# Bonus sums of a linear attention: from row-wise products on GpSimd and VectorE to one-column matmuls on TensorE

**Trace summary.** The page is one execution under the profiler, slowest core; times in us unless marked ns, Lnnn a source line. Parts: engine busy times, 40 slices in busy tenths (PEclk is TensorE's granted clock), DMA queues, the critical chain, the costliest instruction groups (busy, mean ns, idle before and its releaser), DMA issues.

```text
span 803.7 us, 25258 instructions
## 1 busy us (share of the span) xinstructions
PE 732.8 (91%) x10138; PEld 634.6 (79%) x10139; DVE 479.3 (60%) x842; ACT 300.1 (37%) x575; POOL 360.2 (45%) x393
## 2 busy tenths in 40 slices
PE   6989999999999997999989746999999999999993
PEld 3678788887888886787878614999999999989993
DVE  6997888888888887888875470346263446400000
ACT  4243333243332433242344302444444444444441
POOL 6723241514424154533152253466565556655552
PEclk9899999999999999999999977999999999999998
DMA  8440322404053040512003635244336433111100
GB/s 323 161 140 3 140 94 68 160 13 150 28 212 127 36 160 2 200 60 101 23 2 109 229 116 168 84 136 151 125 108 186 134 118 114 37 39 37 39 27 10
DMA packets 32952, 83.80 MB, mean 104 GB/s; under 512 B 3738, under 2 KB 16325, under 8 KB 31328
## 3 DMA queue, kind: packets, MB, share of 16 engines
q1 hardware_dynamic: 27232, 66.50, 24.1%
q0 software_dynamic: 5632, 15.99, 6.1%
HBM read 68.08 MB, written 15.78 MB: 104 GB/s over the span
## 4 chain that ended last, share of the span: by engine, by line
PE 38%; issue 24%; POOL 17%; DVE 11%; ACT 3%; POOLq 2%; DMA 1%; DVEq 0%; ACTq 0%
PE PH L1123 10%; POOL LNT L440 8%; PE PM L1156 6%; PE PL L1035 6%; POOL out_rows L425 3%; PE PL L1067 3%; POOL RKW L417 2%; DVE NMAX L581 2%; DVE T L532 2%; DVE RKW L525 2%; DVE HE L592 2%; PE PL L1051 2%; PE PH L1314 2%; PE PL L1336 2%; PE PL L1095 1%
## 5 line engine op out<-in xcount | busy, mean ns | idle before, releaser
L1336 PE MATMUL PL<-WB,LNT 128*128 x744 | 137.2, 339 | 2.4 <-POOL LNT L440 2.4
L1314 PE MATMUL PH<-WB,XT 128*128 x558 | 138.1, 400 | 0.9 <-POOL XT L432 0.9
L1123 PE MATMUL PH<-WB,XT 128*128 128x512 f32 x432 | 117.9, 419 | 18.2 <-DVE XT L574 15.4
L1336 PEld LDWEIGHTS PL<-WB,LNT 128*128 128x128 f32 x744 | 128.1, 188 | 2.6 <-issue 2.6
L767 DVE CAST WB<-RAW 128x512 fp32r<-128x512 f32 x84 | 45.7, 558 | 128.1 <-PE PH L1314 82.8
L1314 PEld LDWEIGHTS PH<-WB,XT 128*128 128x128 f32 x558 | 102.4, 188 | 24.1 <-issue 1.2
L440 POOL TENSOR_TENSOR LNT<-HE,LNT 128x512 fp32r<-128x512 f32 x62 | 83.7, 1368 | 69.9 <-ACT HE L992 69.9
L1156 PE MATMUL PM<-WB,LNT 128*128 128x394 f32 x576 | 112.2, 347 | 1.1 <-DVE LNT L604 1.1
L1123 PEld LDWEIGHTS PH<-WB,XT 128*128 128x128 f32 x432 | 80.8, 196 | 40.5 <-DVE XT L574 21.0
L1156 PEld LDWEIGHTS PM<-WB,LNT 128*128 128x128 f32 x576 | 102.9, 188 | 3.1 <-issue 1.3
L525 DVE TENSOR_TENSOR RKW<-RKW,T 112x1024 f32<-112x1024 f32 x60 | 88.0, 1467 | 19.7 <-PE PL L1035 19.6
(11 more groups left out here) (162 smaller groups left out, 1037.8 us busy)
## 6 DMA issues: line engine op xcount, KB each, us to landing
RAW<-in_w SPq DMA_DIRECT2D x32, 768.0 KB, 4.5
RKW<-in_rkw SPq DMA_DIRECT2D x12, 1024.0 KB, 5.3
RAW<-in_rk_rows SPq DMA_DIRECT2D x12, 768.0 KB, 4.3
RKW<-xs POOLq DMA_DIRECT2D x33, 193.0 KB, 2.7
RKW<-in_rkw SPq DMA_DIRECT2D x12, 512.0 KB, 6.3
xs<-A SPq DMA_DIRECT2D x8, 579.0 KB, 5.3
V<-in_v SPq DMA_DIRECT2D x12, 384.0 KB, 6.6
RKW<-in_w_in SPq DMA_DIRECT2D x1, 1536.0 KB, 9.6
```

Source lines behind the costliest of these rows:

```text
L1123: last = nc.tensor.matmul(PH[:, 512 * half:512 * half + 512], XT[m % 2][x][:, k * P:(k + 1) * P], WIN[w][:, k, 512 * half:512 * half + 512 ...
L1314: last = nc.tensor.matmul(PH[:, 512 * half:512 * half + 512], XST[x][:, k * P:(k + 1) * P], WB[:, bass.ds(off + (w * WSZ + k * F + 512 * h ...
L1336: last = nc.tensor.matmul(PL[:, F + 512 * par:F + 512 * par + DM], HRT[x][:, k * P:(k + 1) * P], WB[:, bass.ds(off + ((2 + w) * WSZ + k * ...
```

**Timings so far.**

| what | value |
|---|---|
| median of 3 runs | 811.16 us (808.78 to 811.4) |
| the profiled execution, its span | 805.31 us, 803.7 us |
| mean granted TensorE clock | 0.975 |
| TensorE matmul busy | 732.8 us (91%) |
| VectorE busy | 479.3 us (60%) |
| ScalarE busy | 300.1 us (37%) |
| GpSimd busy | 360.2 us (45%) |
| HBM read | 68.08 MB |

**Task.**

```python
state = np.zeros((B, H, D, D), dtype=np.float32)
for t in range(S):
    kt, vt, rt, wt = (k[:, :, t], v[:, :, t], r[:, :, t], w[:, :, t])
    cur = np.einsum('bhd,bhe->bhde', u[None] * kt, vt)
    y[:, :, t] = np.einsum('bhd,bhde->bhe', rt, state + cur)
    state = wt[:, :, :, None] * state + np.einsum('bhd,bhe->bhde', kt, vt)
...
x = _moe_ref(x=x, **moe_kwargs)
return _moe2_ref(x=x, **moe2_kwargs)
```

**Change tried.** The rows of r and k and their load are gone, and so are u in rows, both GpSimd passes of `product` and VectorE's reduction. GpSimd (VectorE for chunk 0) now multiplies the transposed r and k of a chunk, as loaded, into `Z`. TensorE multiplies each block of Z, as weights, by one column of u, into 8 free columns of each of the two score banks, and VectorE copies them to `C0`. The bonus of chunk g+1 stands ahead of level 2 of chunk g on TensorE; that of chunk 0 ahead of its own level 1, that of chunk 1 after its own level 0 in another bank. `decay` at level 0 also waits until the product has read r and k; level 3 waits until the sums have been copied out.

```diff
@@ buffers
-        RKR = RAW[:, WSZ:WSZ + 4 * DM].rearrange("p (r x) -> p r x", r=2)
-        U = RAW[:, WSZ + 4 * DM:WSZ + 5 * DM]
+        Z = RAW[:, WSZ:WSZ + W]
+        U = sb("U", [P, HP])
...
@@ sync
-            def load_rows(g):
-                sp.dma_start(RKR.rearrange("p r x -> p (r x)"), rk_rows[g, :, :]).then_inc(s["rkr_in"], 16)
...
             load(0)
+            sp.dma_start(U[:, :], u_cols).then_inc(s["u_in"], 16)
             sp.dma_start(WIN_RAW[:, :, :], w_in.rearrange("(k p) f -> p k f", p=P)).then_inc(s["win_in"], 16)
-            load_rows(0)
-            sp.dma_start(U, u_rows).then_inc(s["u_in"], 16)
...
             for g in range(1, NG + 1):
                 if g + 1 < NG:
                     sp.wait_ge(s["kv_done"], g)
                     load(g + 1)
                     load_v(g + 1)
-                if 3 <= g + 2 < NG:
-                    sp.wait_ge(s["c0_ready"], g + 2)
-                    load_rows(g + 2)
...
@@ gpsimd
             def product(g):
-                r, k = RKR[:, :, 0:DM], RKR[:, :, DM:2 * DM]
-                pool.wait_ge(s["rkr_in"], 16 * (g + 1))
-                nc.gpsimd.tensor_tensor(r, r, k, ALU.mult).then_inc(s["z_step"], 1)
-                pool.wait_ge(s["z_step"], g + 1)
-                nc.gpsimd.tensor_tensor(r, r, U.unsqueeze(1).to_broadcast([P, 2, DM]), ALU.mult).then_inc(s["z_ready"], 1)
+                pool.wait_ge(rk_in[g % 2], 16 * (g // 2 + 1))
+                pool.wait_ge(s["c0_done"], g)
+                nc.gpsimd.tensor_tensor(Z, RKW[g % 2][:, 0, :], RKW[g % 2][:, 1, :], ALU.mult).then_inc(s["z_ready"], 1)
...
@@ vector
+            def product(g):
+                dve.wait_ge(rk_in[g % 2], 16 * (g // 2 + 1))
+                nc.vector.tensor_tensor(Z, RKW[g % 2][:, 0, :], RKW[g % 2][:, 1, :], ALU.mult).then_inc(s["z_ready"], 1)
+
             def bonus(g):
-                dve.wait_ge(s["z_ready"], g + 1)
+                dve.wait_ge(s["c0_done"], g + 1)
                 if g >= 1:
                     dve.wait_ge(s["diag_filled"], g)
-                nc.vector.tensor_reduce(C0[:, :].rearrange("p (r h) -> p r h", r=2), RKR[:, :, 0:DM].rearrange("p r (h d) -> p r h d", h=H), AX,
-                                        ALU.add).then_inc(s["c0_ready"], 1)
+                    fence(dve)
+                for hh in range(2):
+                    of = PM[hh][:, 0:2 * HP] if g == 1 else PL[:, 512 * hh + 256:512 * hh + 256 + 2 * HP]
+                    last = nc.vector.tensor_copy(C0[:, 2 * HP * hh:2 * HP * hh + 2 * HP], of)
+                last.then_inc(s["c0_ready"], 1)
...
             def decay(g, l):
...
                     dve.wait_ge(w_chunk_in[g % 2], 16 * (g // 2 + 1))
+                    dve.wait_ge(s["z_ready"], g + 1)
...
-                if 1 <= g < NG - 1:
-                    bonus(g + 1)
                 if g == 1:
                     wout_low(0)
                 if now:
                     decay(g, 2)
                     scores(g, 2)
+                    if 1 <= g < NG - 1:
+                        bonus(g + 1)
                     pyramid(g, 2)
...
@@ tensor, in levels(g, l)
+                if g == 0 and l == 1:
+                    bonus(0, beside_levels)
+                elif g == 0 and l == 2:
+                    pe.wait_ge(s["c0_ready"], 1)
+                elif 1 <= g < NG - 1 and l == 2:
+                    bonus(g + 1, beside_levels)
+                elif 1 <= g < NG - 1 and l == 3:
+                    pe.wait_ge(s["c0_ready"], g + 2)
...
+            def bonus(g, bank):
+                pe.wait_ge(s["z_ready"], g + 1)
+                if g == 0:
+                    pe.wait_ge(s["u_in"], 16)
+                else:
+                    pe.wait_ge(s["c0_ready"], g)
+                for pr in range(2):
+                    for q in range(HP):
+                        for hh, j in ((0, 0), (1, 1), (0, 1), (1, 0)):
+                            b = q * B + 2 * pr + j
+                            at = pr * HP + q
+                            last = nc.tensor.matmul(bank(hh)[cols(j), at:at + 1], Z[rows(hh), b * C:(b + 1) * C], U[rows(hh), q:q + 1],
+                                                    start=True, stop=True)
+                last.then_inc(s["c0_done"], 1)
+
+            def beside_levels(hh):
+                return PL[:, 512 * hh + 256:512 * hh + 512]
...
                 if now:
                     levels(g, 0)
+                if g == 1:
+                    bonus(1, lambda hh: PM[hh])
```

More of the change, by code:

```diff
@@ L35, in view, with build @@
     return bass.AP(tensor=x.tensor, offset=x.offset + at, ap=[list(x.ap[0])] + [list(d) for d in dims])
-def build(nc, rkw, rk_rows, v, u_rows, w_in, g_ln, w_out, w_gate, w1, w2, out):
+def build(nc, rkw, v, u_cols, w_in, g_ln, w_out, w_gate, w1, w2, out):
     f32, f32r, bf16, i32, u32 = mybir.dt.float32, mybir.dt.float32r, mybir.dt.bfloat16, mybir.dt.int32, mybir.dt.uint32
@@ L128, in build @@
         RANK = PM[0][:, 0:2 * E].rearrange("p (i e) -> p i e", i=2)
-        names = ("rk0_in", "rk1_in", "w0_in", "w1_in", "v0_in", "v1_in", "rkr_in", "u_in", "wg_in", "gln_in", "win_in", "wout_in",
+        names = ("rk0_in", "rk1_in", "w0_in", "w1_in", "v0_in", "v1_in", "u_in", "wg_in", "gln_in", "win_in", "wout_in",
                  "consts", "ident_ready", "consts_f", "mask_step", "mask_made", "mask_ready", "win_high", "win_split", "gw_ready",
                  "mean_done", "wc_ready", "wct_done", "wct_copied", "wl_done", "wl_copied", "wout_high", "wl_high", "wout_split",
-                 "z_step", "z_ready", "c0_ready", "a0_zeroed", "diag_filled", "diag_merged",
+                 "z_ready", "c0_done", "c0_ready", "a0_zeroed", "diag_filled", "diag_merged",
                  "lev_done", "lev_copied", "decayed", "t_done", "state_read", "y_done", "y_copied", "kt_done", "kt_copied", "kv_done",
@@ L236, in _ @@
             load_v(1)
-            sp.wait_ge(s["c0_ready"], 1)
-            load_rows(1)
             sp.wait_ge(s["win_split"], 4)
             load(1)
-            sp.wait_ge(s["c0_ready"], 2)
-            load_rows(2)
             for g in range(1, NG + 1):
@@ L260, in _ @@
             sp.wait_ge(s["w2_split"], 1)
-            sp.wait_ge(s["c0_ready"], NG)
+            sp.wait_ge(s["c0_done"], NG)
             sp.wait_ge(s["kv_done"], NG)
@@ L318, in diagonal @@
                                         view(IDJ[:, 0:1], 0, [[0, 2], [0, 2 * HP], [1, C]]),
-                                        view(C0[:, 0:1], 0, [[1, 2], [2, 2 * HP], [0, C]]),
+                                        view(C0[:, 0:1], 0, [[2 * HP, 2], [1, 2 * HP], [0, C]]),
                                         ALU.mult).then_inc(s["diag_filled"], 1)
@@ L361, in _ @@
             nc.gpsimd.tensor_tensor(IDJ[:, :], IDENT[:, 0:C], IDENT[:, C:P], ALU.add).then_inc(s["ident_ready"], 1)
-            pool.wait_ge(s["u_in"], 16)
-            product(0)
             pool.wait_ge(s["ident_ready"], 2)
@@ L649, in route2 @@
                 nc.vector.tensor_copy(POS[c % 2][:, :], POSF[:, :]).then_inc(s["pos_ready"], 1)
+            product(0)
             for g in range(NG + 2):
@@ L665, in _ @@
                     scores(g, 1)
+                    if g == 0:
+                        bonus(0)
                     pyramid(g, 1)
@@ L680, in _ @@
                     scores(g, 2)
+                    if 1 <= g < NG - 1:
+                        bonus(g + 1)
                     pyramid(g, 2)
                 if g == 0:
-                    bonus(0)
                     win_low(1)
@@ L1072, in k_transposed @@
             def k_transposed(g):
+                if g == 0:
+                    pe.wait_ge(s["c0_ready"], 2)
                 for pr in range(2):
@@ L1378 @@
         "v": by_rows(v).reshape(NG, P, 2 * DM),
-        "rk_rows": np.concatenate([by_rows(r), by_rows(k)], axis=3).reshape(NG, P, 4 * DM),
-        "u_rows": np.broadcast_to(u.reshape(1, DM), (P, DM)),
+        "u_cols": np.pad(u.reshape(HP, 2, D).transpose(1, 2, 0), ((0, 0), (0, P // 2 - D), (0, 0))).reshape(P, HP),
         "w_in": moe_w_in,
```

**Estimate beforehand.** The prediction took TensorE to bound the attention stage. Nine chunks at 6.3 us (57 us), a loss of 2 in chunk 1 and a gain of about 4 in the first chunk made +55: 866 us, range 845 to 884.

**Outcome.** Change in run time: +8.1%.

The changed kernel takes 875.22 us (median of 4 runs, 874.9 to 877.11); the kernel before, beside it, 811.28 us (808.78 to 812.44). The ratio is 1.0809, 95% interval 1.0768 to 1.085: 64 us slower, inside the forecast range and 9 us above its point. The mean granted TensorE clock fell from 0.975 to 0.922.

A forecast was written before the change was run, and what follows sets the result against it.

The forecast's parts named there:

- The chain that makes TensorE wait: Attention stage, bonus ahead of level 2: load lands 5.3 us after issue, product 2.64, bonus 1.0; level 2 starts 5.2 us later.
- The clock: TensorE after each such wait: a lowered granted clock, up to 2.9 us of lost work, taken as 1.8 us.
- What comes back: VectorE sums (0.94 us a chunk) and one GpSimd pass removed: 0.7 us a chunk given back.
- Nine chunks at 6.3 us: Loss a chunk of 5.2 + 1.8 - 0.7 = 6.3 us, for nine chunks 57 us.
- Chunk 1: Chunk 1 has other TensorE work at the place of the wait and loses 2 us.
- The first chunk: The first chunk, freed of GpSimd passes beside VectorE, gains about 4 us.
- The rival: Set against the wait when experiments began: the loss is 64 added matmul records a chunk, score-bank copies, two hand-overs; no chance given.

**Why the prediction was right.**

It forecast 866 us (845 to 884) and slower by a chance of 0.95; 875.22 us was measured against 811.28.

The main cause is the place of the new matmuls in TensorE's order. The bonus of the next chunk stood ahead of level 2, but its input is the GpSimd product of r and k that are loaded only once the state products before have freed their buffer. TensorE sat idle for 43.2 us in ten chunks, at most 4.6 us at a time, and in the chunk whose timeline is shown (load issued at 256.23 us) the clock granted after the wait was 0.56 for 7.2 us. With the same work one level later TensorE waits for no product at all, and the kernel took 808.31 us, 0.5% less than the kernel before (interval 0.1 to 0.8%).

That the forecast of each chunk came out nearly right in sum is in part luck: the clock's share was too small, the other terms were too large, and the errors cancel in part. By the times at which the load of r and k is issued, chunks 2 to 9 took 279.17 us in the kernel before, 331.76 in the changed kernel, 278.15 with the bonus one level later and 307.34 with the wait filled by matmuls, which keeps the wait but not the lowered clock (first and last load, in this order, one profiled execution of each):

```profile
82.55 0.33 SPq L193 DMA_DIRECT2D RKW<-in_rkw  x1
361.72 0.34 SPq L193 DMA_DIRECT2D RKW<-in_rkw  x1
...
91.31 0.33 SPq L190 DMA_DIRECT2D RKW<-in_rkw  x1
423.07 0.34 SPq L190 DMA_DIRECT2D RKW<-in_rkw  x1
...
86.06 0.33 SPq L190 DMA_DIRECT2D RKW<-in_rkw  x1
364.21 0.34 SPq L190 DMA_DIRECT2D RKW<-in_rkw  x1
...
88.03 0.33 SPq L190 DMA_DIRECT2D RKW<-in_rkw  x1
395.37 0.34 SPq L190 DMA_DIRECT2D RKW<-in_rkw  x1
```

The measured column is worked out from these four sums, an eighth of each difference: filled less later for the wait, changed less filled for the clock, later less before for the last term.

| us a chunk | forecast | measured |
|---|---|---|
| wait for the product | 4.2 | 3.65 |
| lowered clock after it | 1.8 | 3.05 |
| bonus matmuls less VectorE's relief | 1.0 - 0.7 | -0.13 |
| sum | 6.3 | 6.57 |

Point by point:

- **The chain that makes TensorE wait: right.** The forecast was load issue, 5.3 us to landing, one GpSimd pass of 2.64 us, and 1.0 us for the bonus, so level 2 starts 5.2 us later. In the chunk shown it was 5.05, 2.34 and 1.03, and level 2 started 4.97 us later. With the wait filled by matmuls the kernel took 850.71 us (846.89 to 855.37), against 808.31 with the bonus one level later: the wait alone costs some 42 us by these medians, 35 us by the two profiled executions.
- **The clock: right in kind, too small.** The forecast took 1.8 us a chunk. Between levels 2 and 3 of the chunk shown the same matmuls took 2.94 us more, close to the upper bound of 2.9 that the first chunk of before had given. Filling the wait with matmuls returned some 24 us, 3.05 a chunk over chunks 2 to 9. The Trainium skill, "TensorE: Matmul & The Clock Gate", section "HAM oscillation — how this bites in real kernels", tells of a kernel whose wait for a transfer recurs with each tile, so that each tile starts at the lower clock. By that, filling the wait should return time although the data come no sooner, and the run agrees: the granted clock after the filled wait was 1.00 and 850.71 us were measured instead of 875.22.
- **What comes back: small, as forecast.** The forecast gave back 0.7 us a chunk for VectorE's relief. In the chunk shown, level 3 to the next load took 0.65 us less. TensorE's waits for the split of x fell from 15.4 to 0.5 us, and with the bonus one level later to 1.5. But that kernel was hardly faster than before: TensorE's waits for VectorE's routing rose there from 6.5 to 13.2 us, where a small comparison of the routing, 0.18 us at the median before, took 1.76 beside a GpSimd pass. This is read from the trace; no run took it apart.
- **Nine chunks at 6.3 us: right.** Chunks 2 to 9 lost 6.6 us each; chunk 10, up to its state products, lost 7.1. Together 60 us, forecast 57.
- **Chunk 1: missed.** The forecast was a loss of 2 us, because other TensorE work stands there ahead of the bonus. The trace gives 46.51 us from this load to the next instead of 37.92, a loss of 8.6. The wait was 2.79 us. Behind it the granted clock stayed at 1.00 for 2 us, was 0.53 from 56.2 to 63.4 us, and 0.53 again from 67.4 to 77.6, behind a wait of 2.52 us for VectorE; the kernel before waited 2.63 us at that place and had 0.56 only from 60.4 to 64.3. The forecast gave this chunk no clock term at all. But the new wait is not shown to be what lowers the clock here. With the bonus one level later it is gone, and the granted clock was still 0.55 from 54.5 to 58.3 us and 0.54 from 62.3 to 72.4; the chunk took 40.99 us. With the wait filled it took 44.60, at a clock of 0.54 from 46.0 to 53.0 us, ahead of the bonus. How much of this chunk's loss the change causes stays open.
- **The first chunk: missed.** It was to gain 4 us, since GpSimd's passes no longer run beside VectorE. The load of chunk 1 was issued 1.2 us earlier (26.18 instead of 27.36), but that of chunk 2 came 0.2 us later (44.80 instead of 44.63). The three other kernels, which are the same up to there, issued it at 43.43, 44.65 and 45.07 us: a gain of 4 us shows in none of them. The bonus of chunks 0 and 1 adds 1.26 and 1.09 us to TensorE there. No run took this apart.

The rival, that the added matmuls, copies and hand-overs are the loss, is refuted: leaving out 31 of 32 products with the wait kept returned only 8.5 us (866.77), and keeping all of them without the wait cost nothing against the kernel before, what VectorE's relief returned being counted in.

**What to carry to other kernels.**

Before new work is put into the order of an engine that is nearly always busy, follow its input back to the transfer and compare the time at which it is ready with the start of the slot; here the product was ready 7.4 us after its load's issue and the slot came 3.7 us after it, and with the next slot, 5.9 us on, the kernel was no slower than before. Add to each idle wait of TensorE what the clock takes afterwards: here ten waits of 43 us in all were followed by some 24 us of lost clock. Work taken off an engine that is not waited for longest returns little: with the bonus one level later VectorE was busy 9 us less than before and GpSimd 28, for some 9 us of added matmuls, and the gain was 0.5%.

**What the runs showed of the hardware.**

- The clock also fell after waits shorter than the ones forecast: after an idle 2.8 us in the first chunk of the kernel before the granted clock was 0.50, and after an idle 2.63 us in its chunk 1 it was 0.56 over 3.9 us. With the wait cut to 0.44 us by filler matmuls it stayed at 1.00.
- It fell without any wait, too. In chunk 1 of the run with the bonus one level later TensorE was at work all the time, at the end on matmuls of 8 columns (52.70 to 54.5 us), and the granted clock (the number behind the five engines) went from 1.00 to 0.55; the kernel before did the same work there and kept 1.00. What set it off is not shown:

```profile
49.36:54.50 5.14, 5.14 (x91) 4.41 (x91) 4.23 (x2) 2.25 (x2) 2.39 (x1) 1.00 0.43 171
54.50:58.30 3.80, 3.80 (x12) 3.00 (x12) 3.30 (x4) 0.47 (x2) 0.00 (x0) 0.55 0.00 0
```

- A GpSimd pass over 128x1024 took 2.34 us where VectorE had almost nothing to do (0.79 us of work in 4.4) and 2.76 in the chunk shown of the run with the bonus one level later. The other way round, VectorE's decay pass of 112x1024 took 1.45 us on average in the kernel before (62 to 420 us) and 1.23 in the changed kernel (72 to 470 us). With the bonus one level later it also took 1.23; there GpSimd's passes met smaller passes instead, a join of 112x128 (1.72 us on average, 0.28 in the changed kernel) and the comparison of 128x16 (1.76 instead of 0.18).
